# Attention's value products in one run behind the fourth score tile instead of two runs

**Profiler page.** The page is one execution under the profiler, slowest core; times in us unless marked ns, Lnnn a source line. Parts: engine busy times, 40 slices in busy tenths (PEclk is TensorE's granted clock), DMA queues, the critical chain, the costliest instruction groups (busy, mean ns, idle before and its releaser), DMA issues.

```text
span 984.8 us, 16868 instructions
## 1 busy us (share of the span) xinstructions
PE 960.1 (97%) x5464; PEld 805.4 (82%) x5465; DVE 649.3 (66%) x1259; ACT 515.6 (52%) x1077; POOL 447.8 (45%) x318
## 2 busy tenths in 40 slices
PE   7999999999989999999999999999999999999998
PEld 4777777777678888888888788999999999999997
DVE  4787877878646444444444467777777777777664
ACT  5999898887314311013120365555555655555653
POOL 3565675867685973036452454332322322322222
PEclk9999999999899999999999999999999999999999
DMA  9555564843857653135641110020100100200000
GB/s 216 145 157 152 149 201 112 237 156 123 308 193 250 218 173 129 43 128 213 258 168 49 57 44 1 1 65 1 33 33 1 37 28 1 65 1 1 33 1 32
DMA packets 51016, 103.73 MB, mean 105 GB/s; under 512 B 7425, under 2 KB 16641, under 8 KB 50433
## 3 DMA queue, kind: packets, MB, share of 16 engines
q1 hardware_dynamic: 35216, 58.06, 20.0%
q10 hardware_dynamic: 12816, 35.33, 10.0%
q0 software_dynamic: 2912, 9.44, 3.0%
HBM read 82.62 MB, written 20.19 MB: 104 GB/s over the span
## 4 chain that ended last, share of the span: by engine, by line
PE 85%; DVE 6%; DMA 3%; ACT 3%; issue 2%; POOL 1%; SPq 1%; ACTq 0%; DVEq 0%; POOLq 0%
PE scores L1717 6%; PE scores L1719 6%; PE scores L1718 6%; PE average L1625 5%; PE average L1627 4%; PE average L1626 4%; PE scores L1614 4%; PE scores L1616 4%; PE scores L1615 4%; PE average L1495 4%; PE average L1734 2%; PE mix L1735 2%; PE turned L1734 2%; PE average L1735 2%; PE turned L1735 2%
## 5 line engine op out<-in xcount | busy, mean ns | idle before, releaser
L654 POOL TENSOR_TENSOR g_lo<-g,g_hi 128x384 fp32r<-128x384 f32 x96 | 97.8, 1019 | 275.1 <-ACT g_hi L895 274.6
L617 POOL TENSOR_TENSOR ring<-ring 128x2048 fp32r<-128x2048 f32 x28 | 128.3, 4619 | 93.7 <-ACT ring L824 77.4
L824 ACT ACTIVATE ring<-ring 128x2048 fp32r<-128x2048 f32 x28 | 52.2, 1908 | 175.6 <-PE average L1627 74.7
L885 ACT ACTIVATE sq<-scores 128x384 f32<-128x384 f32 x96 | 47.2, 491 | 164.2 <-PE scores L1719 164.2
L1717 PE MATMUL scores<-yt_hi,w_in_hi 128*128 128x384 f32 x384 | 131.1, 341 | 1.7 <-DVE yt_lo L1335 1.7
L1719 PE MATMUL scores<-yt_hi,w_in_lo 128*128 128x384 f32 x384 | 129.5, 337 | 0.0
L1718 PE MATMUL scores<-yt_lo,w_in_hi 128*128 128x384 f32 x384 | 128.8, 335 | 0.0
L1327 DVE COPY_PREDICATED ser<-big,th 128x384 f32<-128x384 int32 x96 | 119.1, 1241 | 3.3
L1322 DVE TENSOR_TENSOR ser<-ser,sq 128x384 f32<-128x384 f32 x96 | 55.8, 582 | 95.9 <-ACT ser L888 95.9
L1614 PE MATMUL scores<-ring,xt_hi 128*128 x200 | 81.6, 408 | 2.4 <-issue 1.4
L1625 PE MATMUL average<-ring,hidt_hi 128*128 x200 | 80.6, 403 | 1.2 <-DVE hidt_lo L1192 1.2
(11 more groups left out here) (300 smaller groups left out, 2464.2 us busy)
## 6 DMA issues: line engine op xcount, KB each, us to landing
ring<-in_w ACTq DMA_DIRECT2D x12, 2048.0 KB, 9.1
q_sb<-in_qt SPq DMA_DIRECT2D x46, 288.0 KB, 4.2
k_sb<-in_kt SPq DMA_DIRECT2D x32, 288.0 KB, 4.3
xin<-x_sorted SPq DMA_DIRECT2D x27, 256.0 KB, 2.7
y_sorted<-y_sb SPq DMA_DIRECT2D x25, 256.0 KB, 2.3
v_sb<-in_v SPq DMA_DIRECT2D x16, 256.0 KB, 2.9
ring<-in_w SPq DMA_DIRECT2D x8, 512.0 KB, 5.0
ring<-in_w SPq DMA_DIRECT2D x2, 2048.0 KB, 11.6
```

The source lines that it names most:

```text
L617: pool.tensor_tensor(ring[:, ring_at(k), 1, part], ring[:, ring_at(k), 1, part].bitcast(F32), ring[:, ring_at(k), 0, part].bitcast(F32), A ...
L654: pool.tensor_tensor(g_lo[:, t % GRING, :], g32[:, t % 2, :], g_hi[:, t % GRING, :].bitcast(F32), ALU.subtract).then_inc(g_lo_ok, 1)
```

**Starting point.**

| | before |
|---|---|
| median of 3 runs | 985.88 us (984.74 to 987.63) |
| profiled execution, its own time | 986.86 us |
| its span | 984.8 us |
| PE busy | 960.1 us, 97% |
| DVE busy | 649.3 us, 66% |
| ACT busy | 515.6 us, 52% |
| POOL busy | 447.8 us, 45% |
| value products (L1495) | x256, 28.5 to 238.2 us |

**Task.**

```
q, k, v: (4, 8, 576, 64)                      # batch, head, row, width
a       = softmax(causal(q @ k.T / 8))
local   = a @ v
mem_out = phi(q) @ M_prev / (phi(q) @ z_prev)
x       = g * mem_out + (1 - g) * local       # g = sigmoid(beta) of the head
x (2304 x 512) -> logits = x @ w_gate -> one expert: relu(x @ w1[e]) @ w2[e], gated
y -> h = y @ w_in; out = (h - tanh(h)) @ w_out
```

**Modification.** In steps of pairs 1 to 15, `average(n - 1, [0, 1])` and `average_first(n - 1)` leave TensorE's step 1, where they stood between the third score tile and the turn of the second. They now stand in step 2, behind the fourth score tile and right ahead of `average(n - 1, [2, 3, 4])`. On DVE, `move_first`, which copies the small product out, goes from step 1 to step 2, behind the maxima of the fourth score tile. Nothing is computed otherwise; the last pair's own products (n = NP) stay where they were.

```
@@ vector @@
                     if m + 1 < NP * QT:
                         top(m + 1)
+                    if i == 2 and 1 <= n < NP:
+                        move_first(n - 1)
...
                     if i == 0 and n >= 2 and n != NP:
                         mix(n - 2, QT - 1)
-                    if i == 1 and 1 <= n < NP:
-                        move_first(n - 1)
                     if i == 3 and 1 <= n <= NP:
                         mix(n - 1, 0)
@@ tensor @@
                     if 1 <= n <= NP:
-                        if i == 1 and n < NP:
-                            average(n - 1, [0, 1])
-                            average_first(n - 1)
                         if i == 1 and n == NP:
                             average(n - 1, [0])
                             average_first(n - 1)
                             average(n - 1, [1])
-                        if i == 2:
+                        if i == 2 and n < NP:
+                            average(n - 1, [0, 1])
+                            average_first(n - 1)
+                            average(n - 1, [2, 3, 4])
+                        if i == 2 and n == NP:
                             average(n - 1, [2, 3, 4])
```

**Predicted.** The prediction took the all but full tensor queue to bound the attention, with ScalarE second. From 985.9 us it added 9 us for six pairs with partial logits and took off 1 us for nine others: 994 us, range 985 to 1002 us.

**After the run.** Run time went up by 1.9%.

| | before | after |
|---|---|---|
| median | 986.49 us (984.74 to 987.63, 4 runs) | 1005.45 us (1002.59 to 1007.32, 4 runs) |
| ratio to before | | 1.0192, 95% interval 1.0171 to 1.0212 |
| span of the profiled execution | 984.8 us | 1002.9 us |
| PE busy | 960.1 us, 97% | 962.2 us, 96% |
| end of the value products (start of the last L1491 group) | 238.47 us | 256.94 us |

A forecast was written before the change was run, and what follows sets the result against it.

The forecast's parts named there:

- in pairs with partial logits the fourth score tile can't start earlier: Six attention pairs: tile waits for ScalarE to empty its bank, starts at most 0.2 us earlier; 1.5 us each, 9 us.
- a stall of some 0.7 us in step 1 of the nine other pairs: Nine pairs without partial logits: the second tile's turn needs its Exp, so the tensor queue stalls some 0.7 us.
- the earlier fourth score tile pays that stall back: Same nine pairs: tile over 1 us earlier, DVE now waits 0.74 us for it; net gain 0.1 us each, 1 us.
- The forecast's second credit: Same nine pairs: turns that waited 0.5 us for Exp no longer would; counted within the 0.1 us gain each.
- the strongest way to the other side: Attention: ScalarE paces pairs, six absorb their stall, nine gain 0.5 us each; about 981.5 us; over 0.3% faster given 0.14.

**Why the direction was right and the size was half.**

The main cause: the first two value products of each pair and the small one (1.9 us of TensorE's queue) had covered a stretch in which that queue may do nothing else. Taken out, they leave it standing there (0.97 us in most pairs without partial logits, 1.48 to 2.00 us in the six with them), and their whole time has to be worked off behind the fourth score tile all the same. With the change in the six pairs with partial logits alone the kernel took 998.61 us, with the change in the nine others alone 993.16 us, against 985.03 us before. With only the small product moved and the two large ones left in place, pairs without partial logits kept their 12.78 us and the kernel took 986.84 us.

- **Forecast: in pairs with partial logits the fourth score tile can't start earlier, because ScalarE empties its bank late; 1.5 us each, 9 us in all.** Right. The wait appeared (1.48 us in pair 6), that tile started 0.15 us earlier, and five of these pairs became 1.5 to 1.7 us longer, the last one about 0.9 us: 9.1 us in all. That the sum fits so closely is in part luck, since five pairs lie above the forecast's 1.5 us and one well below. With the change in these six pairs alone the kernel took 998.61 us against 985.03 us before; its profiled execution, 998.00 us, holds 3.2 us of two stretches at half clock. The cause was shown by taking the wait away: with the partial logits copied out ahead of the k and q copies, the order of the products left as changed, these pairs got 1.3 to 1.4 us each back and the kernel took 994.89 us instead of 1005.45 us (9.1 us less by the ratios). The Trainium skill, in Perfetto Trace Analysis, section Matmuls, advises that independent matmul groups rotate through different PSUM banks so that ScalarE or DVE empties one while the next group runs. The trace agrees: here two groups share a bank, and without a filler between them the emptying is a stall of 1.48 us.
- **Forecast: a stall of some 0.7 us in step 1 of the nine other pairs.** The stall came and was under-sized: 0.97 us in pair 2, and 1.76 us in pair 12.
- **Forecast: the earlier fourth score tile pays that stall back, since DVE waits for it and turns wait for Exp; a gain of 0.1 us a pair, 1 us in all.** This is the step that failed. With the change in these nine pairs alone the kernel took 993.16 us against 985.03 us: a loss of 8.1 us by the medians, 7.3 us by the ratio of 1.0074, where a gain of 1 us was forecast. In pair 2 the fourth score tile did start 0.76 us earlier against ScalarE's k copy (0.42 instead of 1.18 us behind it). But ScalarE began that tile's Exp 4.83 us behind its k copy in both kernels, since its own queue holds it there: DVE's wait for the tile was idle time off the chain, and shortening it bought nothing. What the chain needed next was the third tile's turn and the fifth score tile, and these came 0.97 us later. DVE, which starts its long run of maxima, mixes and copies with the fifth tile, started it 0.96 us later. The forecast's second credit was real but small: before, TensorE stood for 0.29 us ahead of the second half of the fourth tile's turn (the 0.5 us was that of its weight load), and this wait is gone. What reached the chain of it is that DVE's run up to the next pair's first maxima takes 2.72 instead of 2.90 us. Of 0.96 us 0.18 us were so given back, and 0.78 us of each such pair were not. This path is read from the trace of the two kernels; no run tests it alone.
- **Forecast: the strongest way to the other side was that ScalarE paces the pairs and hides the stall.** It does not: its idle time grew, from 0.67 to 1.01 us before the first tile's Exp in pair 2, and no group of pairs gained.
- **Not in the forecast: pair 12**, which lost 2.98 us. With the change in the nine pairs alone it lost 1.41 us, at full clock: five routing instructions (0.8 us) stand on DVE ahead of the copy that the turn waits for, the products had covered that too, and the stall is 1.76 us. With DVE's mix moved behind that copy it was 1.09 us and the pair 0.70 us shorter. The other 1.57 us are a stretch at half clock, described below.

The rows of pair 2 on which the failed step rests, in the kernel before:

```profile
42.30 1.17 ACT L715 ACTIVATE k_hi<-k_sb 128x1152 fp32r<-128x1152 f32 x1
43.48 0.47 PE L1383 MATMUL scores<-k_hi,q_st 128*128 128x512 f32 x1
...
47.13 0.69 ACT L680 ACTIVATE prob<-scores,nmx 128x512 f32<-128x512 f32 x1
48.01 0.76 DVE L976 TENSOR_REDUCE nmx<-scores 128x1 f32<-128x576 f32 x1 [0.24 <-PE scores L1398]
...
50.91 0.42 DVE L979 TENSOR_REDUCE nmx<-scores 128x2 f32<-128x256 f32 x1
```

and in the changed kernel:

```profile
42.61 1.17 ACT L715 ACTIVATE k_hi<-k_sb 128x1152 fp32r<-128x1152 f32 x1
43.03 0.48 PE L1383 MATMUL scores<-k_hi,q_st 128*128 128x512 f32 x1
...
47.44 0.69 ACT L680 ACTIVATE prob<-scores,nmx 128x512 f32<-128x512 f32 x1
49.28 0.76 DVE L976 TENSOR_REDUCE nmx<-scores 128x1 f32<-128x576 f32 x1 [0.24 <-PE scores L1398]
...
52.00 0.41 DVE L979 TENSOR_REDUCE nmx<-scores 128x2 f32<-128x256 f32 x1
```

In sum, of the 18.9 us by which the attention of the profiled execution is longer from its first k copy: 9 us forecast and about 9.1 us found for the six pairs; -1 us forecast and about 8.2 us found for the nine; 1.6 us for the clock, which the forecast did not have.

The tensor queue could not help itself: in the 0.97 us ahead of the second tile's turn in pair 2 no matmul ran, although products whose inputs were there, as they had run at this place in the kernel before, stood further back in the queue. By the Trainium skill, TensorE: Matmul & The Clock Gate, Part 2, only weight loads are pulled ahead and matmuls stay in program order; the trace agrees.

**What to carry to other kernels.**

Independent work in an in-order queue is worth most where its neighbours wait for other engines: before moving it, list what the queue could do at that spot without it, and price the move as the stall left there, not as zero because the work is the same. A wait of another engine that gets shorter is a gain only if that engine's next result was on the chain; check what holds that result, its own queue or the input. When one late release makes the stall (here a bank emptied behind two long copies), moving that release up can win back most of what the filler's new place had cost (here 8.0 of 9.1 us), and a stall that two engines end within a few tenths of a us is not shortened by freeing the one that the profile names: here 0.39 us less at the first wait became nothing at the next tile. Where one of them is held longer by itself, as DVE is in pair 12, the same move gave 0.70 us.

**What the runs showed of the hardware.**

TensorE's granted clock fell to 1.2 GHz, half of 2.4 GHz, for a stretch of about 3 us inside the attention in three of the five kernels with stalls: the changed one, the one with the change in the six pairs alone, and the one with DVE's mix behind its copy. The profiles of the kernel before and of the small product moved alone have none there (the one before has one behind the attention, at 248 to 257 us). Windows of the changed kernel (us, each engine's busy time, then granted clock, DMA share, GB/s):

```profile
187.00:193.00 6.00, 4.56 (x34) 3.60 (x32) 5.58 (x24) 3.91 (x15) 3.80 (x6) 1.00 0.64 185
193.00:195.00 2.00, 1.11 (x5) 1.14 (x6) 1.97 (x5) 2.00 (x5) 1.37 (x2) 0.76 0.84 208
195.00:197.00 2.00, 2.00 (x8) 1.09 (x8) 0.76 (x3) 1.98 (x7) 2.00 (x1) 0.50 0.80 209
197.00:199.00 2.00, 2.00 (x14) 0.82 (x14) 1.07 (x1) 1.90 (x4) 1.27 (x2) 0.89 0.75 204
```

TensorE stood for 1.76 us up to 193.89 us, and had been busy for 4.56 us of the first 6 us, which hold the start of that stall. The kernel with the change in the six pairs has two such stretches; the first:

```profile
142.00:144.00 2.00, 1.13 (x4) 0.67 (x4) 0.00 (x0) 2.00 (x7) 2.00 (x1) 0.94 0.83 254
144.00:146.00 2.00, 2.00 (x9) 0.78 (x10) 1.23 (x1) 1.63 (x3) 0.75 (x2) 0.50 0.28 89
```

It comes behind a stall of 1.69 us and the second, at 205 us, behind one of 1.70 us. With the mix behind the copy, the stretch is in pair 5, behind a stall of 1.68 us. Each of the four made its pair 1.6 to 1.7 us longer. Other stalls of the same size were not followed by one: 1.69, 1.70 and 2.00 us in the changed kernel itself, and the 1.77 us of pair 12 with the change in the nine pairs alone. So a stall near 1.7 us can cost as much again, but need not. Why one and not another was not settled.
